# Attention scores from three products over 64 rows instead of two over 128

**Profiler page.** One profiled execution on the slowest core, in us unless ns is written; L12 is line 12 of the kernel. 1 busy time (PEld: TensorE's weight loads), 2 busy tenths in 40 slices (PEclk: granted clock), 3 DMA queues, 4 the chain that ended last, 5 costly groups with the idle time before them and its releaser, 6 DMA issues.

```text
span 1173.5 us, 18509 instructions
## 1 busy us (share of the span) xinstructions
PE 1134.1 (97%) x6648; PEld 1030.8 (88%) x6648; DVE 699.4 (60%) x1471; ACT 559.0 (48%) x1083; POOL 298.3 (25%) x346
## 2 busy tenths in 40 slices
PE   5899999999899999999999999999999999999998
PEld 4676777776599999999999999999999999999997
DVE  6888888888599878878787895331121121211211
ACT  4788888888655545444454555332121221211211
POOL 5888888987200000000000014630000000000000
PEclk7899999999999999999999999999999999999999
DMA  6343333322421000000000012410000000000000
GB/s 156 70 104 76 81 104 78 79 64 85 141 76 47 1 1 1 0 0 0 0 0 0 10 31 70 126 54 27 1 27 0 0 27 0 15 12 0 28 1 27
DMA packets 32044, 47.45 MB, mean 40 GB/s; under 512 B 5872, under 2 KB 15088, under 8 KB 31984
## 3 DMA queue, kind: packets, MB, share of 16 engines
q1 hardware_dynamic: 31504, 46.09, 14.7%
q10 hardware_dynamic: 480, 0.59, 0.2%
HBM read 41.94 MB, written 4.72 MB: 40 GB/s over the span
## 4 chain that ended last, share of the span: by engine, by line
PE 82%; POOL 6%; DVE 6%; issue 3%; ACT 2%; DMA 1%; ACTq 0%; POOLq 0%; DVEq 0%
PE YB L343 6%; PE YB L345 6%; PE YB L344 6%; PE HB L343 6%; PE HB L344 6%; PE HB L345 6%; PE AB L343 4%; PE OB L411 4%; PE BB L345 4%; PE OB L410 4%; PE AB L344 4%; PE AB L345 4%; PE BB L344 4%; PE BB L343 4%; PE OB L409 4%; DVE nmax L736 3%
## 5 line engine op out<-in xcount | busy, mean ns | idle before, releaser
L899 DVE TENSOR_TENSOR bc<-AB,bc 128x384 f32<-128x384 f32 x72 | 40.1, 557 | 262.1 <-ACT bc L702 262.1
L928 POOL TENSOR_TENSOR W<-stage,W 128x512 fp32r<-128x512 f32 x39 | 53.0, 1381 | 432.7 <-ACT W L491 432.6
L702 ACT ACTIVATE bc<-BB 128x384 f32<-128x384 f32 x72 | 35.3, 490 | 262.6 <-PE BB L345 259.6
L343 PE MATMUL YB<-g_hi,W 128*128 128x384 f32 x384 | 129.9, 338 | 4.2 <-DVE g_lo L816 4.2
L345 PE MATMUL YB<-g_hi,W 128*128 128x384 f32 x384 | 129.7, 338 | 0.0
L343 PE MATMUL HB<-x_hi,W 128*128 128x384 f32 x384 | 129.6, 337 | 0.0
L344 PE MATMUL YB<-g_lo,W 128*128 128x384 f32 x384 | 129.6, 337 | 0.0
L344 PE MATMUL HB<-x_lo,W 128*128 128x384 f32 x384 | 129.3, 337 | 0.0
L345 PE MATMUL HB<-x_hi,W 128*128 128x384 f32 x384 | 129.1, 336 | 0.0
L736 DVE TENSOR_REDUCE nmax<-S 128x1 f32<-128x576 f32 x139 | 104.6, 753 | 26.8 <-PE S L239 14.7
L503 ACT ACTIVATE e_sb<-S,nmax 128x576 f32<-128x576 f32 x139 | 101.4, 742 | 14.4 <-DVE nmax L736 11.3
(11 more groups left out here) (94 smaller groups left out, 2660.0 us busy)
## 6 DMA issues: line engine op xcount, KB each, us to landing
stage<-w SPq DMA_DIRECT2D x68, 256.0 KB, 2.7
qk_raw<-qkT SPq DMA_DIRECT2D x32, 288.0 KB, 3.9
v_sb<-v SPq DMA_DIRECT2D x16, 320.0 KB, 2.9
out<-xT SPq DMA_DIRECT2D x18, 256.0 KB, 2.6
qk_raw<-qkT SPq DMA_DIRECT2D x30, 144.0 KB, 3.4
qk_raw<-qkT SPq DMA_DIRECT2D x30, 128.0 KB, 3.8
qk_raw<-qkT SPq DMA_DIRECT2D x30, 16.0 KB, 3.4
qk_raw<-qkT ACTq DMA_DIRECT2D x2, 144.0 KB, 5.4
```

The lines of the kernel that those rows point to most:

```text
L343: pe.matmul(o, w_hi, m_hi, start=first, stop=False)
L928: pool.tensor_tensor(w_slot(at, 1), stage[stage_of[q]][:], w_slot(at, 0).bitcast(f32), ALU.subtract).then_inc(s_wlo, 1)
```

**Timings so far.**

| what | value |
|---|---|
| time, median of 3 (lowest to highest) | 1174.91 us (1174.9 to 1176.6) |
| the profiled execution, its own time | 1175.79 us |
| span of the profiled execution | 1173.5 us |
| mean granted clock of TensorE, share of full speed | 0.99 |
| busy, share of the span: PE, DVE, ACT, POOL | 97%, 60%, 48%, 25% |
| busy between 120 and 180 us, of 60 us: PE, DVE, ACT, POOL | 57.59, 52.33, 50.17, 51.18 us |
| busy between 360 and 420 us, of 60 us: PE, DVE, ACT, POOL | 60.00, 51.24, 31.01, 0.00 us |

**Reference program.**

```python
scores = scale * np.matmul(q, k.transpose(0, 1, 3, 2))     # q, k, v: 4 x 8 heads x 576 x 64
thresh = np.max(scores, axis=-1, keepdims=True) - tau
scores = np.where(scores >= thresh, scores, -1e9)
attn = softmax(scores)
x = (attn @ v), heads side by side: 2304 x 512
h = x @ w_in                                               # 512 x 2048
x = (h * np.tanh(softplus(h))) @ w_out
return ((x @ w_a) * (x @ w_b)) @ w_out2                    # 512 x 1536, 1536 x 512
```

**Change tried.** A score tile is formed from six products over 64 rows instead of four over 128. The first 288 keys lie in rows 0 to 63 and the last 288 in rows 64 to 127, high and low parts side by side; the high and the low part of q are tensors of their own, each held in both halves of the rows. For each of hi x hi, hi x lo and lo x hi there are two products, one in each group of rows, into the two halves of the tile, which lie in different PSUM banks. The keys are thereby loaded once, in 128 rows by 288 columns; the scale goes onto the keys instead of the queries; the keys of the tail tile's second head stay in rotated order, and the evacuation of its transposes puts the blocks in place with three operations instead of two. The start and one wait of the weight load are adapted to it.

```diff
-            q_t, k_hi, k_lo = [None, None], [None, None], [None, None]
+            q_hi, q_lo, k_hl = [None, None], [None, None], [None, None]
             for i in (1, 0):
-                q_t[i] = sb1(f"q_t{i}", [P, QW], f32r)
-                k_hi[i] = sb1(f"k_hi{i}", [P, 2, SEQ], f32r)
-                k_lo[i] = sb1(f"k_lo{i}", [P, 2, SEQ], f32r)
-            qk_raw = [sb1(f"qk_raw{i}", [P, 2, 2, SEQ]) for i in (1, 0)][::-1]
+                q_hi[i] = sb1(f"q_hi{i}", [P, QW], f32r)
+                q_lo[i] = sb1(f"q_lo{i}", [P, QW], f32r)
+                k_hl[i] = sb1(f"k_hl{i}", [P, 2, 2, HALF], f32r)
+            qk_raw = [sb1(f"qk_raw{i}", [P, 4 * SEQ - P]) for i in (1, 0)][::-1]
...
+        HALVES = [slice(0, HD), slice(HD, P)]
+
+        def raw_q(i):
+            return qk_raw[i][:, 0:2 * SEQ].rearrange("p (h s) -> p h s", h=2)
+
+        def raw_k(i):
+
+            return qk_raw[i][:, 2 * SEQ:3 * SEQ].rearrange("p (h s) -> p h s", h=2)
+
         LEFT = SEQ % P
-        ZERO_A = 4 * P + LEFT
+        ZERO_A = SEQ
         BQ = ZERO_A + P
 
-        def tail_of(h, half):
-
-            if h == 0:
-                return [(0, HALF, half * HALF)]
-            if half == 0:
-                return [(0, HALF, LEFT)]
-            return [(0, HALF - LEFT, LEFT + HALF), (HALF - LEFT, HALF, 0)]
+        def queries(t, h):
+            return t[:, h * BQ:h * BQ + SEQ]
...
             def load_qk(p):
 
-                for half in range(2):
-                    rows = slice(half * HD, (half + 1) * HD)
-                    raw = qk_raw[p % 2]
-                    sp.dma_start(raw[rows, 0, :, :], qkT[p, :, 0, :, :]).then_inc(s_qk[p % 2], 16)
-                    sp.dma_start(raw[rows, 1, 0, LEFT:], qkT[p, :, 1, 0, 0:SEQ - LEFT]).then_inc(s_qk[p % 2], 16)
-                    sp.dma_start(raw[rows, 1, 0, 0:LEFT], qkT[p, :, 1, 0, SEQ - LEFT:]).then_inc(s_qk[p % 2], 16)
-                    sp.dma_start(raw[rows, 1, 1, :], qkT[p, :, 1, 1, :]).then_inc(s_qk[p % 2], 16)
+                for half, rows in enumerate(HALVES):
+                    sp.dma_start(raw_q(p % 2)[rows, 0, :], qkT[p, :, 0, 0, :]).then_inc(s_qk[p % 2], 16)
+                    sp.dma_start(raw_q(p % 2)[rows, 1, LEFT:], qkT[p, :, 1, 0, 0:SEQ - LEFT]).then_inc(s_qk[p % 2], 16)
+                    sp.dma_start(raw_q(p % 2)[rows, 1, 0:LEFT], qkT[p, :, 1, 0, SEQ - LEFT:]).then_inc(s_qk[p % 2], 16)
+                    sp.dma_start(raw_k(p % 2)[rows, :, :],
+                                 qkT[p, :, :, 1, half * HALF:(half + 1) * HALF]).then_inc(s_qk[p % 2], 16)
...
-            for half in range(2):
-                sp.dma_start(qk_raw[0][half * HD:(half + 1) * HD, 0, :, :], qkT[0, :, 0, :, :]).then_inc(s_qk0[0], 16)
+            for half, rows in enumerate(HALVES):
+                sp.dma_start(raw_q(0)[rows, 0, :], qkT[0, :, 0, 0, :]).then_inc(s_qk0[0], 16)
+                sp.dma_start(raw_k(0)[rows, 0, :], qkT[0, :, 0, 1, half * HALF:(half + 1) * HALF]).then_inc(s_qk0[0], 16)
...
-                    pe.wait_ge(s_zero, 4)
+                    pe.wait_ge(s_zero, 6)
...
-                q, khi, klo = q_t[p % 2], k_hi[p % 2], k_lo[p % 2]
-                if t == 4:
-                    for half in range(2):
-                        o = scores_in(n)[:, half, :]
-                        for h in range(2):
-                            z = q[:, 4 * P:5 * P] if h == 0 else q[:, 5 * P:6 * P]
-                            for a, b, k0 in tail_of(h, half):
-                                pe.matmul(o[:, a:b], z, khi[:, h, k0:k0 + b - a], start=h == 0, stop=False)
-                                last = pe.matmul(o[:, a:b], z, klo[:, h, k0:k0 + b - a], start=False, stop=h == 1 and b == HALF)
-                else:
-                    h, b = t // 5, t - 5 * (t // 5)
-                    q0 = P * b + h * (BQ + LEFT)
-                    for half in range(2):
-                        o, cols = scores_in(n)[:, half, 0:HALF], slice(half * HALF, (half + 1) * HALF)
-                        pe.matmul(o, q[:, q0:q0 + P], khi[:, h, cols], start=True, stop=False)
-                        last = pe.matmul(o, q[:, q0:q0 + P], klo[:, h, cols], start=False, stop=True)
+                hi, lo, k = q_hi[p % 2], q_lo[p % 2], k_hl[p % 2]
+                products = ((hi, 0), (hi, 1), (lo, 0))
+                heads = range(2) if t == 4 else [t // 5]
+                for h in heads:
+                    q0 = (4 * P + h * P) if t == 4 else h * (BQ + LEFT) + (t - 5 * h) * P
+                    for i, (q, part) in enumerate(products):
+                        first, end = i == 0 and h == heads[0], i == 2 and h == heads[-1]
+                        for half, rows in enumerate(HALVES):
+                            last = pe.matmul(scores_in(n)[:, half, 0:HALF], q[rows, q0:q0 + P], k[rows, part, h, :],
+                                             start=first, stop=end)
                 last.then_inc(s_S, 1)
...
                 if w == 0:
-                    act.activation(q_t[p % 2][:, h * BQ:h * BQ + SEQ], qk_raw[p % 2][:, h, 0, :], ACT.Copy,
-                                   scale=SCALE).then_inc(s_hi, 1)
+                    act.activation(queries(q_hi[p % 2], h), raw_q(p % 2)[:, h, :], ACT.Copy).then_inc(s_hi, 1)
                 else:
-                    act.activation(k_hi[p % 2][:, h, :], qk_raw[p % 2][:, h, 1, :], ACT.Copy).then_inc(s_hi, 1)
+                    act.activation(k_hl[p % 2][:, 0, h, :], raw_k(p % 2)[:, h, :], ACT.Copy, scale=SCALE).then_inc(s_hi, 1)
...
                 if i == 4:
-                    for h in range(2):
-                        done = act.activation(to[:, 5 * h:5 * h + 4, 4 * P:SEQ],
-                                              PT[u % 2][:].rearrange("p (j c) -> p j c", c=P)[:, :, h * HD:(h + 1) * HD], ACT.Copy)
+                    low, high = HALVES
+                    by_block = PT[u % 2][:].rearrange("p (j c) -> p j c", c=P)
+                    act.activation(to[:, 0:4, 4 * P:SEQ], by_block[:, :, 0:HD], ACT.Copy)
+                    act.activation(to[high, 4:8, 4 * P:SEQ], by_block[low, :, HD:P], ACT.Copy)
+                    done = act.activation(to[low, 5:9, 4 * P:SEQ], by_block[high, :, HD:P], ACT.Copy)
                 elif i == 5:
                     for h in range(2):
-                        done = act.activation(to[h * HD:(h + 1) * HD, 4, 4 * P:SEQ],
+                        done = act.activation(to[h * HD:(h + 1) * HD, 4 + 4 * h, 4 * P:SEQ],
                                               PT[u % 2][0:HD, h * HD:(h + 1) * HD], ACT.Copy)
...
             dve.wait_ge(s_hiA, 1)
-            low = slice(HD, P)
-            dve.scalar_tensor_tensor(out=q_t[0][low, 0:SEQ], in0=qk_raw[0][low, 0, 0, :], scalar=SCALE,
-                                     in1=q_t[0][low, 0:SEQ].bitcast(f32),
+            dve.tensor_tensor(queries(q_lo[0], 0), raw_q(0)[:, 0, :], queries(q_hi[0], 0).bitcast(f32),
+                              ALU.subtract).then_inc(s_loA, 1)
+            dve.wait_ge(s_hiA, 2)
+            dve.scalar_tensor_tensor(out=k_hl[0][:, 1, 0, :], in0=raw_k(0)[:, 0, :], scalar=SCALE,
+                                     in1=k_hl[0][:, 0, 0, :].bitcast(f32),
                                      op0=ALU.mult, op1=ALU.subtract).then_inc(s_loA, 1)
-            dve.wait_ge(s_hiA, 2)
-            dve.tensor_tensor(k_lo[0][:, 0, :], qk_raw[0][:, 0, 1, :], k_hi[0][:, 0, :].bitcast(f32),
-                              ALU.subtract).then_inc(s_loA, 1)
...
             def split_lo(p, h):
                 if p >= PAIRS:
                     return
                 n = 4 * p - 2 + 2 * h
-                q, q_hi = qk_raw[p % 2][:, h, 0, :], q_t[p % 2][low, h * BQ:h * BQ + SEQ]
+                k = raw_k(p % 2)[:, h, :]
                 pool.wait_ge(s_hi, n + 2)
-                pool.tensor_tensor(k_lo[p % 2][:, h, :], qk_raw[p % 2][:, h, 1, :], k_hi[p % 2][:, h, :].bitcast(f32),
+                pool.tensor_scalar(k, k, SCALE, 1.0, ALU.mult, ALU.mult).then_inc(s_scale, 1)
+                pool.tensor_tensor(queries(q_lo[p % 2], h), raw_q(p % 2)[:, h, :], queries(q_hi[p % 2], h).bitcast(f32),
                                    ALU.subtract).then_inc(s_lo, 1)
-                pool.tensor_scalar(q, q, SCALE, 1.0, ALU.mult, ALU.mult).then_inc(s_scale, 1)
-                pool.wait_ge(s_lo, n + 1)
                 pool.wait_ge(s_scale, n // 2 + 1)
-                pool.tensor_tensor(q_hi, qk_raw[p % 2][low, h, 0, :], q_hi.bitcast(f32), ALU.subtract).then_inc(s_lo, 1)
-                pool.wait_ge(s_lo, n + 2)
+                pool.tensor_tensor(k_hl[p % 2][:, 1, h, :], k, k_hl[p % 2][:, 0, h, :].bitcast(f32),
+                                   ALU.subtract).then_inc(s_lo, 1)
...
```

More of the change, by code:

```diff
@@ L474, in weight_hi @@
                     act.wait_ge(s_lo, 4 * PAIRS - 2)
-                elif q == 2:
+                elif q == 1:
                     act.wait_ge(s_S, TILES * (PAIRS - 1))
@@ L614, in _ @@
```

(12 more changed lines are left out.)

**Outcome.** Change in run time: +0.28%.

The changed kernel takes 1179.24 us (median of 8, 1177.98 to 1181.13) against 1176.24 us for the kernel before on the same chips (median of 8, 1174.90 to 1177.18). The ratio is 1.0028, 95% interval 1.0018 to 1.0037: slower by about 3 us. The profiled execution took 1178.67 us, its span is 1176.9 us.

The account below looks back on a forecast made before the run. VectorE was taken to pace the attention stage, its waits for scores capping the gain at about 23 us. Gains of 5 + 5 + 1, minus about 2 for switches, gave 9 us: 1166 us, 8 times in 10 between 1151 and 1184.

Parts of the forecast that it names:

- the overlapping products: Score tiles in attention: three overlapping pairs take about 0.39 us against 0.53 for four products, 0.13 us off some 39 waits, about 5 us.
- switching between whole-array and half-array products: TensorE in attention: entering and leaving the split array costs about 2 us, taken off the sum of gains.
- some 39 waits: VectorE's waits for scores on ordinary tiles, 60 to 300 us: 10.8 us in all, each to shrink by 0.13 us.
- 20 us of waits for scores: VectorE, 60 to 300 us: 10.8 us on ordinary and 9.1 on tail tiles; about 23 in the whole stage, the most winnable.
- ScalarE gains 0.6 us a pair in the key copies and loses 0.4 in the tail: ScalarE in attention: key copies gain 0.6 us a pair, tail evacuation loses about 0.4; net effect nothing.
- GpSimd's shorter split: GpSimd in attention: split 1.04 us shorter before a tail tile it holds in every second pair, about 5 us gained.
- the start: Start of the kernel: shorter loads gain at most 1 us.
- The strongest way to the other side: Score tiles: no overlap, or six weight loads set the pace; 0.26 us more per tile, about 1188 us; slower by over 0.2%: 0.24.

**Why the prediction was wrong.**

It forecast 1166 us, 9 us faster; measured were 1179.2 us against 1176.2, 3 us slower. The change is a sum of one gain and two costs, read from runs that undo the costs: **with the product form and the third operation both undone, so that the new loads and splits are left, the kernel took 0.9930 of the time before, 8.2 us less; the products over 64 rows add 6.4 us to that, the third operation on the tail transposes another 5.2.** Taken in the other order, the third operation adds 5.4 us and the products 6.1, so the two costs are independent within the uncertainty of the ratios, 1 to 1.6 us each. Either cost undone alone (1174.0 us with two operations, 1173.5 us with products over 128 rows) brings the kernel below the time before, so neither is the cause by itself. Only the third operation is expensive wherever it stands: put alone into the kernel before, it cost 4.0 us, and the products over 64 rows alone 1.3; there part of their time fell into TensorE's waits for the mask, which went from 3.7 to 1.8 us.

- *TensorE: the overlapping products would save 5 us, less about 2 for switching between whole-array and half-array products.* This is the step that failed, and the one with the largest error: from a gain of 3 to a cost of 6.4 us. The overlap came, 0.13 us for each pair of products behind the first. But the switch was mis-sized. It was taken as a small correction, and it stands at both sides of a tile: the transposes between two score tiles went from 0.35 to 0.58 us, and the tile itself, forecast to lose 0.13, only from 0.64 to 0.60. From one score tile over a block of transposes and a second score tile to the values product it takes 1.78 us, with products over 128 rows 1.69. With two operations kept, the period of two pairs on TensorE is 35.41 us with the products over 64 rows and 34.45 with those over 128, and the first feed-forward product starts 5.6 us later (299.0 against 293.4). The Trainium skill says on its page "TensorEngine Tiling (Array Packing)", in "Key Properties", that changing the tiling mode drains TensorE; the trace agrees, with weight loads in front of score tiles that stand idle 0.17 us and wait for nothing but the issue, 65 times between 60 and 292 us, where with products over 128 rows none is listed.
- *Only some 39 waits would feel it, since VectorE sets the pace; its 20 us of waits for scores are the most that can be won.* These waits did not go with the time: between 60 and 300 us they were 19.9 us in the kernel before and 20.0 us with both costs undone, which is 8.2 us faster. In the chain of waits that ended last, between 60 and 290 us, TensorE's products held some 40% in the kernel before and 72% in the changed one, where GpSimd's hold was gone. With one of three products left out, about 21 us of TensorE time turned into 16.6 us of the kernel. So a saving or a cost on TensorE had to be counted for all 144 tiles, at some 80% of its size, and not for the tiles whose wait the trace lists.
- *ScalarE gains 0.6 us a pair in the key copies and loses 0.4 in the tail: nothing.* The balance of busy time is not what counts. The three operations follow one another on the way from the tail's transposes to the next transpose into the same buffer. They take 1.17 us there (144.67 to 145.84) against 0.66 for two, and in every second pair that transpose has no values product ahead of it to hide this: its start moved 0.50 us. The period of two pairs is 0.54 us longer than with two operations (35.95 against 35.41 us), so this move is nearly all of it. Eight periods are 4.3 us, and the first feed-forward product starts 4.4 us later (303.4 against 299.0); the rest of the 5.2 us was not traced to a cause. The key copies come down to 433 ns from 680; what that is worth alone was not measured.
- *GpSimd's shorter split would give 5 us, the start 1.* Right in kind, a little small: 8.2 us, both together, once the two costs are out. The split became 0.86 us shorter, not 1.04. In the chain of the kernel before it stands ahead of the denominators of a group of five tiles, the tail tile among them; VectorE's reciprocal waits for them, behind it the row maximum and the mask, and behind the mask TensorE's next score tile. Between 60 and 292 us TensorE waited for such masks of ordinary tiles 3.7 us, in 7 waits; with both costs undone 0.9 us, in one. Some 1.4 us of the 8.2 is not the split: the tail tile there has 8 products in place of 10 and is 0.09 us shorter, 1.23 against 1.32 us, 16 times. The chain's values products that stand as sixteen mark the period of two pairs. It is 35.13 us in the kernel before, 34.45 with both costs undone, 35.95 in the changed kernel; the fences stand in this order, four periods each:

```profile
91.28 2.09 PE XO L280 x16
...
231.81 2.09 PE XO L280 x16
```

```profile
88.62 2.09 PE XO L278 x16
...
226.42 2.09 PE XO L278 x16
```

```profile
90.58 2.09 PE XO L278 x16
...
234.36 2.09 PE XO L278 x16
```

With both costs undone, the six periods between the first such mark (56.2 us before) and the last (266.9) win 4.0 us; 2.0 us are won ahead of the first mark and 1.1 behind the last, up to the first feed-forward product. How much of the 2.0 is the shorter loads and how much the split was not separated. The changed kernel loses 5.0 us in the same six periods; it reaches the first mark 1.5 us earlier and wins 0.6 behind the last, which leaves 2.9.

- *The strongest way to the other side* was put as row groups that do not overlap, or weight loads that set the pace (1188 us). The first did not happen. Nor did the number of loads make the cost: with two products per half in place of three, as many loads as over 128 rows, the transposes between score tiles still took 0.59 us. What happened is that weight loads did not run ahead across the change of form, and that the added ScalarE operation was in the way of TensorE.

**What to carry to other kernels.**

Count the changes between whole-array and half-array products, not only the columns that overlap: where score tiles of 0.6 us alternated with short blocks of transposes, the change cost more than the overlap of six products gave. An added operation on an engine with room was not free where a buffer's release waited for it: look up who waits next for that buffer and what stands between. When a change relieves one holder of the chain, ask which engine is next in it, since its time then counts in full.

**What the hardware showed that was not expected.**

- Products over two groups of 64 rows ran side by side: a pair of 288 columns each started 0.13 us behind the pair before, as one product over 128 rows did behind the one before.
- A change between whole-array and half-array products left the weight load idle for 0.17 us, in either direction, where nothing else held it; in front of a score tile it moved the first product by 0.23 us (0.58 against 0.35 us of transposes).
- A ScalarE copy of 64 rows by 256 took as long as one of 128 rows by 256 (376 and 380 ns against 383 in the changed kernel). Three in a row, two of which move data to the other half of the rows, started 0.39 us apart, while two over 128 rows took only 0.66 us in all. Why the two overlap and the three do not was not tried.
